# Router logits of four chunks on VectorE, with weight blocks streamed from memory, in a fused attention, gated MLP and mixture-of-experts kernel

### What is the reference?

```python
# retention-like attention: 4 batches, 8 heads, 576 positions, head size 64
ret = scale * (q @ k.T) * Dmat            # Dmat: gamma**(i-j) below the diagonal
x = (ret @ v)  ->  [2304 tokens, 512]
# gated MLP, d_ff = 1536
x = (sigmoid(x @ w_gate) * (x @ w_val)) @ w_out
# mixture of experts: 8 experts, top 2, F = 1024
logits = x @ w_gate2                       # [2304, 8]
noise_scale = log1p(exp(x @ w_noise))      # [2304, 8]
noisy = logits + noise_scale * noise
top2 = argpartition(-noisy, 2)[:, :2];  top2_w = softmax over the two
for each expert e: out[mask] += top2_w * (relu(x[mask] @ w1[e]) @ w2[e])
```

### What was edited?

- The turns and logits of chunks 1 to 4 (12 of 18 tiles) leave TensorE. VectorE computes each of the 16 columns of a tile by one `tensor_tensor_reduce` of `yt` with a copy of that column of the router weights, spread over all partitions (`wr_all`, 32 KiB a partition). The columns of the first two tiles stand after `x_rest` of the next chunk, those of the third tile ahead of the products of the next chunk's blocks 0 to 2 and in the router's first step. The router's steps begin one block later.
- To make the rows for `wr_all`, TensorE turns the router weights once (`turn_wr`), ScalarE copies and stores them, and SyncE loads them back, broadcast.
- `wr_all` takes the place of weight blocks 4 to 7. So blocks 4 to 11 in their split form are stored to memory by GpSimd's queue during attention (1 MiB each), and in chunks 2 to 5 SyncE streams them back into a ring of four, in the place of blocks 8 to 11. Blocks 0 to 3 are kept.
- The weights of blocks 3 to 11 are laid out and loaded by block of 128 columns instead of by 384.
- The first 384 rows of each expert's region are filled with pads ahead of the first scatter; the other 256 rows and the zeroing of the result follow that scatter.

```diff
+        wa_sb = Region(64 * KIB, 24 * KIB).place("wa_sb", [P, 4, KB, CH], F32R)
+        wb_sb = Region(88 * KIB, 72 * KIB).place("wb_sb", [P, FB - 3, 4, KB, P], F32R)
+        wr_all = Region(96 * KIB, RING_W * 8 * KIB).place("wr_all", [P, 2 * E, D])
 # SyncE
+            def load_block(f):
+                if f == 9:
+                    sp.wait_ge(attn_ready, 12)
+                for i in range(2):
+                    w = (w_gate, w_val)[i][:, P * f:P * f + P]
+                    sp.dma_start(wb_raw[:, f - 3, 2 + i, :, :], w.rearrange("(k p) f -> p k f", p=P)
+                                 ).then_inc(weight_in[f // 3], 16)
+            def stream(f):
+                sp.dma_start(wb_sb[:, FB - RING_W - 3 + f % RING_W, :, :, :].bitcast(F32).rearrange("p a k c -> p (a k c)"),
+                             w_split[f - HELD]).then_inc(streamed[f % RING_W], 16)
-            with sp.Fori(1, NCH) as c:
-                sp.wait_ge(val_ready, FB * c)
-                load_x(c)
+            sp.wait_ge(val_ready, FB)
+            load_x(1)
+            sp.wait_ge(split_stored, 16 * STREAMED)
+            sp.wait_ge(wr_rows_stored, 16)
+            sp.wait_ge(val_ready, FB + HELD + RING_W)
+            sp.dma_start(wr_all[:, :, :], r_rows.rearrange("(a e) d -> a e d", a=1).to_broadcast([P, 2 * E, D])
+                         ).then_inc(wr_all_in, 16)
+            with sp.Fori(0, NCH - 2) as i:
+                for f in range(HELD, HELD + RING_W):
+                    sp.wait_ge(val_ready, FB * i + FB + f + RING_W + 1)
+                    stream(f)
+                load_x(i + 2)
+                for f in range(HELD + RING_W, FB):
+                    sp.wait_ge(val_ready, FB * i + 2 * FB + f - RING_W + 1)
+                    stream(f)
 # TensorE
+            def turn_wr():
+                for k in range(KB):
+                    mm = pe.matmul(YT[0:2 * E, P * k:P * k + P], wr[:, k, :], ident, start=True, stop=True)
+                mm.then_inc(wr_rows_ready, 1)
+            def mlp(c, prev, turn=None, last=False):
+                streams = turn is not None
                 pe.wait_ge(x_lo_ready, c)
                 for f in range(FB):
+                    home = f + RING_W if streams and HELD <= f < HELD + RING_W else f
+                    if streams and f >= HELD:
+                        pe.wait_ge(streamed[f % RING_W], 32 * turn + 16 * (f // RING_W))
                     pe.wait_ge(sig_ready, FB * prev + FB + f - 1)
-                    gate(f)
+                    gate(f, home)
                     pe.wait_ge(h_ready, FB * prev + FB + f - 1)
-                    val(f)
-                    if f == 0:
+                    val(f, home)
+                    if not streams and f == 0:
                         turn_y(prev, 2)
-                    if f == 1:
+                    if not streams and f == 1:
                         logits(prev, 2)
-                    if f == 6:
+                    if f == (7 if streams else 6):
                         positions(prev)
 # output(): turns and logits of tiles 0 and 1 only where first or last
-                        if j and f == 3:
+                        if on_pe and j and f == 3:
                             turn_y(c, j - 1)
-                        if j and f == 9:
+                        if on_pe and j and f == 9:
                             logits(c, j - 1)
 # VectorE
+            def logits(c, turn, j, columns, first=False):
+                if 0 in columns:
+                    dve.wait_ge(y_copied, TJ * c + j + 1)
+                for e in columns:
+                    n = 2 * E * j + e
+                    if not first or n >= 2:
+                        dve.wait_ge(logit_step, 2 * E * TJ * turn + n - 1)
+                    spent = (yT[:, :, :].rearrange("p k t -> p (k t)"), bank[6][:, :])[n % 2]
+                    dve.tensor_tensor_reduce(spent, yt[:, j, 0:D], wr_all[:, e, :], 1.0, 0.0, ALU.mult, ALU.add,
+                                             lg[:, j, e:e + 1]).then_inc(logit_step, 1)
+            COLUMNS = (range(0, 5), range(5, 9), range(9, 13))
+            LAST_COLUMNS = range(13, 2 * E)
+            def mlp(c, prev, turn=None, last=False):
                 at = [0]
+                later = 2 if turn is None else 3
                 for f in range(FB):
+                    if turn is not None and f < 3:
+                        logits(prev, turn, TJ - 1, COLUMNS[f])
                     dve.wait_ge(sig_ready, FB * c + f + 1)
                     dve.wait_ge(val_ready, FB * c + f + 1)
                     tt(h_raw[:, f, :], bank[2 + f % 2][:, 0:CH], sig[f % 2][:, :], ALU.mult).then_inc(h_ready, 1)
                     if f:
                         h_rest(c, f - 1)
-                    if 2 <= f < 8:
-                        router(prev, f - 2, at)
+                    if later <= f < later + 6:
+                        router(prev, f - later, at, turn=turn)
                 h_rest(c, FB - 1)
                 if not last:
                     x_rest(c + 1)
+                    following = 0 if turn is None else turn + 1
+                    if turn is None:
+                        dve.wait_ge(wr_all_in, 16)
+                    logits(c, following, 0, range(2 * E), first=turn is None)
+                    logits(c, following, 1, range(2 * E))
 # GpSimd
+            def store_block(f):
+                pool.wait_ge(weight_lo_ready, 2 * f + 2)
+                pool.dma_start(w_split[f - HELD], wb_sb[:, f - 3, :, :, :].bitcast(F32).rearrange("p a k c -> p (a k c)")
+                               ).then_inc(split_stored, 16)
                 for f in REST_AFTER.get(u, ()):
                     weight_rest(f)
-            weight_rest(10)
-            weight_rest(11)
+                    if f >= HELD:
+                        store_block(f)
+            for f in (10, 11):
+                weight_rest(f)
+                store_block(f)
```

More of the change, by code:

```diff
@@ L43 @@
 OUT_ROWS = N + P
+HELD = 4
+RING_W = 4
+STREAMED = FB - HELD
 C_ID, C_TRI, C_ONE = 0, P, 2 * P
@@ L88, in program @@
         rows = nc.dram_tensor("rows_scratch", (E * REGION, ROW), F32, kind="Internal").ap()
+        r_rows = nc.dram_tensor("r_rows", (2 * E, D), F32, kind="Internal").ap()
+        w_split = nc.dram_tensor("w_split", (STREAMED, P, 4 * KB * P), F32, kind="Internal").ap()
         def sem(name):
@@ L145, in program @@
         x_hi, x_lo, x_raw = Region(52 * KIB, 12 * KIB).split("x", [P, KB, CH])
-        w_sb = Region(64 * KIB, 96 * KIB).place("w_sb", [P, 4, 4, KB, CH], F32R)
-        w_raw = nc.alloc_sbuf_tensor_at("w_raw", [P, 4, 4, KB, CH], F32, offset=base + 64 * KIB)
+        wa_sb = Region(64 * KIB, 24 * KIB).place("wa_sb", [P, 4, KB, CH], F32R)
+        wa_raw = nc.alloc_sbuf_tensor_at("wa_raw", [P, 4, KB, CH], F32, offset=base + 64 * KIB)
+        wb_sb = Region(88 * KIB, 72 * KIB).place("wb_sb", [P, FB - 3, 4, KB, P], F32R)
+        wb_raw = nc.alloc_sbuf_tensor_at("wb_raw", [P, FB - 3, 4, KB, P], F32, offset=base + 88 * KIB)
+        wr_all = Region(96 * KIB, RING_W * 8 * KIB).place("wr_all", [P, 2 * E, D])
         h_hi, h_lo, h_raw = Region(160 * KIB, 36 * KIB).split("h", [P, FB, CH])
@@ L222, in program @@
         weight_in = [sem(f"weight_in{g}") for g in range(4)]
+        split_stored = sem("split_stored")
+        streamed = [sem(f"streamed{i}") for i in range(RING_W)]
+        wr_rows_ready = sem("wr_rows_ready")
+        wr_rows_copied = sem("wr_rows_copied")
+        wr_rows_stored = sem("wr_rows_stored")
+        wr_all_in = sem("wr_all_in")
+        logit_step = sem("logit_step")
+        rest_filled = sem("rest_filled")
         wo_in = [sem(f"wo_in{i}") for i in range(4)]
@@ L331, in program, with weight @@
         HALF_DMAS = P // Q + 1
+        def weight(t, t_b, f, i):
+            return t[:, i, :, P * f:P * f + P] if f < 3 else t_b[:, f - 3, i, :, :]
         def rows_of(t):
@@ L391, in load_unit, with load_weight @@
                 sp.dma_start(kv_in[r][P - TAIL:P, 2 * NBLK, :], vt[b, hp]).then_inc(vt_dma[r], 16)
-            def load_weight(g, i):
-                if g == 3:
-                    sp.wait_ge(attn_ready, 12)
-                w = (w_gate, w_val)[i][:, CH * g:CH * g + CH]
-                sp.dma_start(w_raw[:, g, 2 + i, :, :], w.rearrange("(k p) f -> p k f", p=P)).then_inc(weight_in[g], 16)
+            def load_weight(i):
+                w = (w_gate, w_val)[i][:, 0:CH]
+                sp.dma_start(wa_raw[:, 2 + i, :, :], w.rearrange("(k p) f -> p k f", p=P)).then_inc(weight_in[0], 16)
+            def load_block(f):
+                if f == 9:
+                    sp.wait_ge(attn_ready, 12)
+                for i in range(2):
[5 more added lines that the diff above has]
+                             w_split[f - HELD]).then_inc(streamed[f % RING_W], 16)
             load_unit(0)
@@ L401, in _ @@
             load_unit(2)
-            load_weight(0, 0)
+            load_weight(0)
             load_unit(3)
-            load_weight(0, 1)
```

(147 more changed lines are left out.)

### Where does the old version spend its time?

How to read it: one execution, slowest core, us unless ns; L and a number is a source line. 1 busy time by engine, 2 the same in 40 slices (tenths; PEclk the granted TensorE clock), 3 DMA queues, 4 the chain that set the end, 5 groups by cost and what they waited for, 6 DMA issues and landing times.

```text
span 1002.4 us, 15402 instructions
## 1 busy us (share of the span) xinstructions
PE 980.8 (98%) x6140; PEld 906.0 (90%) x6140; DVE 389.6 (39%) x952; ACT 332.7 (33%) x572; POOL 180.0 (18%) x162
## 2 busy tenths in 40 slices
PE   6899999999999999999999999999999999999996
PEld 6899989989999998998998999889898989898994
DVE  4455331420411320320334566727272644536320
ACT  1332432411511511511423434424243433333320
POOL 3674340100010020020020311110202011111202
PEclk9999999999999999999999999999999999999998
DMA  9986489410020020020018178274635546351403
GB/s 323 363 265 236 162 232 314 140 64 0 1 94 0 0 95 0 0 95 0 1 65 283 66 138 240 57 209 98 187 81 129 144 116 157 106 136 23 115 11 41
DMA packets 74953, 119.89 MB, mean 120 GB/s; under 512 B 12112, under 2 KB 43088, under 8 KB 73744
## 3 DMA queue, kind: packets, MB, share of 16 engines
q1 hardware_dynamic: 58576, 78.62, 25.3%
q0 software_dynamic: 12432, 35.29, 14.7%
q10 hardware_dynamic: 3888, 5.19, 1.4%
HBM read 90.44 MB, written 41.33 MB: 131 GB/s over the span
## 4 chain that ended last, share of the span: by engine, by line
PE 96%; DMA 3%; issue 0%; SPq 0%; POOLq 0%; POOL 0%; ACT 0%
PE bank L519 29%; PE bank L521 29%; PE bank L520 29%; DMA kv_in<-vn 2%; PE bank L581 1%; PE bank L602 1%; PE bank L570 1%; PE bank L532 1%; PE bank L555 1%; DMA result<-y_out,idx 1%; PE bank L594 1%; PE bank L530 1%; PE bank L574 0%; POOLq L86 0%; PE bank L612 0%
## 5 line engine op out<-in xcount | busy, mean ns | idle before, releaser
L519 PE MATMUL bank<-x_hi,w_sb 128*128 128x384 f32 x576 | 194.8, 338 | 0.0
L521 PE MATMUL bank<-x_hi,w_sb 128*128 128x384 f32 x576 | 192.7, 334 | 0.0
L520 PE MATMUL bank<-x_lo,w_sb 128*128 128x384 f32 x576 | 192.6, 334 | 0.0
L1047 DVE TENSOR_TENSOR h_raw<-bank,sig 128x384 f32<-128x384 f32 x64 | 35.7, 558 | 239.6 <-PE bank L521 239.5
L1486 POOL DMA_INDIRECT result<-y_out,idx x40 | 63.6, 1590 | 358.1 <-ACT y_out L948 236.7
L1471 POOL DMA_INDIRECT rows_scratch<-yt,slot_i x36 | 38.6, 1072 | 396.1 <-DVE slot_i L1156 386.9
L520 PEld LDWEIGHTS bank<-x_lo,w_sb 128*128 128x128 f32 x576 | 108.2, 188 | 0.2
L519 PEld LDWEIGHTS bank<-x_hi,w_sb 128*128 128x128 f32 x576 | 108.2, 188 | 0.2
L521 PEld LDWEIGHTS bank<-x_hi,w_sb 128*128 128x128 f32 x576 | 108.1, 188 | 0.0
L519 PE MATMUL bank<-wo_hi,h_hi 128*128 128x512 f32 x216 | 86.5, 400 | 0.0
L519 PE MATMUL bank<-xa_hi,w_hi 128*128 128x384 f32 x256 | 85.8, 335 | 0.0
(11 more groups left out here) (157 smaller groups left out, 1803.4 us busy)
## 6 DMA issues: line engine op xcount, KB each, us to landing
w_in<-w SPq DMA_DIRECT2D x8, 2048.0 KB, 9.1
w_raw<-w SPq DMA_DIRECT2D x32, 512.0 KB, 6.9
rows_scratch<-pads POOLq DMA_DIRECT2D x8, 1290.0 KB, 24.8
xa_in<-rows_scratch SPq DMA_DIRECT2D x32, 192.0 KB, 7.3
result<-zeros POOLq DMA_DIRECT2D x1, 4864.0 KB, 49.8
qk_in<-qT SPq DMA_DIRECT2D x16, 288.0 KB, 5.1
qk_in<-kT SPq DMA_DIRECT2D x16, 288.0 KB, 6.0
kv_in<-kn SPq DMA_DIRECT2D x16, 256.0 KB, 5.8
```

The source lines that it names most:

```text
L519: pe.matmul(o, a_hi, b_hi, start=first, stop=False)
L520: pe.matmul(o, a_hi, b_lo, start=False, stop=False)
L521: return pe.matmul(o, a_lo, b_hi, start=False, stop=last)
L1047: return dve.tensor_tensor(o, a, b, op)
```

### What were the times without the change?

| | |
|---|---|
| median of three runs | 1004.11 us (1004.04 to 1004.62) |
| the profiled execution: its own time, its span | 1004.29 us, 1002.4 us |
| TensorE busy | 980.8 us (98%) |
| VectorE busy | 389.6 us (39%) |
| ScalarE busy | 332.7 us (33%) |
| GpSimd busy | 180.0 us (18%) |
| granted TensorE clock, mean | 0.996 of full speed |
| chain that ended last | TensorE 96%, DMA 3% |
| DMA | 119.89 MB, mean 120 GB/s |

### What was expected?

TensorE was taken to bound the kernel (96% of the chain of waits): 1004.1 - 18.7 (turns, logits) + 1.2 (turning router weights) + 6 (stall) + 1 (late loads) = 993.6, called 993 us; 985 to 1004 in 8 of 10 cases.

### Did it help?

Change in run time: +0.42%.

The changed kernel takes 1007.75 us (median; 1006.12 to 1011.75), against 1004.09 us before in the same runs: the ratio is 1.0042, 95% interval 1.0031 to 1.0053. It is slower by 3.7 us (0.4%, clear of the noise) where 993 us was forecast. Its runs also spread more (5.6 us against 1.1 us); the profiled executions, from which the rows are, took 1008.88 us after and 1004.29 us before.

A forecast was written before the change was run, and what follows sets the result against it.

The forecast's parts named there:

- x_lo moves up to about 300.1 us and the deadline to about 323: Between chunks: x's low part at about 300.1 us, TensorE needing the next chunk's first product by about 323 us.
- the room of 22.4 us: VectorE's time between x_lo and the deadline, set against 22.2 to 25.3 us of work, including 37 of 48 reductions.
- The added transfers: 8 MB of stores in attention, perhaps 1 us of late loads; streamed blocks, three blocks ahead of use, should hide.
- the 6 us of stall in the sum: TensorE waiting for VectorE's late first product: 1.5 us a chunk, 6 us in four chunks.
- The stall of chunks 3 to 5: Expected TensorE stall from VectorE's reductions ahead of the next chunk's first product: 1.5 us in each chunk.
- the middle price in that forecast: Price of one 128x512 reduction on VectorE, expected at 0.6 to 0.69 us; the slower case lay 0.45 us above the middle.
- the overlap of 0.08 us: On VectorE, neighbours' starts overlap by some 0.08 us, so a reduction costs less than the nearest form's 685 ns.
- The saving: Logits and turns of 12 of 18 tiles leave TensorE: 11.5 + 7.2 = 18.7 us, all on the path.
- The 1.2 us for turning the router weights: Added TensorE work, turning the router weights once: about 1.2 us, estimated as four products at twice a turn's rate.
- The 1 us for late loads in attention: 8 MB of added stores while attention already has DMA at 0.70: perhaps 1 us of late loads.
- The other side: Reductions take 1.1 us, 37 overrun by some 18 us a chunk, 72 us in four: about 1058 us; slower 0.19.

### Why was the prediction wrong?

**The main cause.** The change made the kernel 3.7 us slower because TensorE, which had waited nowhere in the chunks, now waits there for VectorE. By the idle time of its rows that is 17.4 us, counted from matmul start to matmul start 18.8 us, and it loses 1.4 us more to the lower clock after the longest wait; that eats the 15.4 us that it gains by leaving out turns and logits. For the profiled executions the sum is -15.4 + 18.8 + 1.4 = +4.8 us, measured +4.6 (1008.88 against 1004.29); the medians lie 3.7 us apart, and the waits of a shorter execution are not on record. Of the 17.4 us, 13.0 us fall in chunk 2. There x landed 21.2 us after its issue, because 9 MB of pads and zeros, moved behind the first scatter, and 4 MB of streamed weight blocks filled the DMA engines; and VectorE stood idle for it, with 37 columns of 0.61 us still to do ahead of the product that TensorE needed.

**Shown by the runs.** With the 16 columns of tile 0 put ahead of the low part of x, and no transfer moved, the changed kernel took 994.0 us instead of 1007.7, and the wait of 12.4 us fell to 2.6 us though x was as late as before. With pads and zeros back ahead of the first scatter it took 999.1 us (x of chunk 2 in 12.2 us); with x ahead of the streamed blocks 1000.6 us (x in 16.2 us in chunk 2, 4.6 us in the later ones). With all three it took 988.8 us, x of chunk 2 landed in 5.2 us and TensorE waited nowhere in chunks 2 to 5. So each of the two transfers makes x late by itself, and together they do more; and the order on VectorE makes most of the 13.0 us: with the 16 columns moved 3.6 us were left, 1.0 us of them TensorE's direct wait for x.

**The step that failed: "x_lo moves up to about 300.1 us and the deadline to about 323".** The prediction let the 37 columns of each chunk begin 11.9 us after the chunk's last val (300.1 less 288.2, if 300.1 is the end of x_lo, as the room of 22.4 us has it). That holds where x lands in the 4.4 us of the old trace: with x put ahead of the streamed blocks the columns of chunks 3 to 5 began after 11.8 us. In the changed kernel x landed in 21.2, 10.5, 9.0 and 8.7 us in chunks 2 to 5, and the columns began after 24.8, 14.2, 12.6 and 12.4 us. The added transfers were priced in attention only; of the streamed blocks it was asked whether they would come in time for their own use (they did, TensorE never waited for them), not what they would hold up; and the move of pads and zeros, which stands in the diff, had no term in the sum. The kernel before held the sign: its load of x for chunk 1 ran beside pads and zeros and took 15.7 us. Against the 6 us of stall in the sum, the waits cost 18.8 us and the clock 1.4 us, 14.2 us more.

**The stall of chunks 3 to 5 came out right by luck.** 1.5 us a chunk was forecast; these three had 2.6, 1.1 and 0.8 us, 4.4 us against 4.5. But the columns cost less than the middle price in that forecast: their records last 0.69 to 0.70 us and start 0.61 us apart, accumulator read included, at the low end of the range that was given (0.6 to 0.69 us); the overlap of 0.08 us that the forecast took off, though the rows it names do not show it, held. So 37 of them take 22.7 us, 0.3 us over the room of 22.4 us, and with x put ahead of the streamed blocks TensorE did wait only 0.23 us a chunk. The other 3.7 us of the 4.4 came of x, which landed 4 to 6 us late.

**The saving was too large by about 2 us.** 18.7 us of busy time less 1.2 us were counted; 15.4 us net came out in the kernel in which the chunks have no wait. A short matmul's busy time overlaps its neighbours': the matmul behind a turn starts 0.35 us after the turn's 0.60 us group began. The 1.2 us for turning the router weights held: the start of the first tile's logits moved from 145.47 to 146.68 us.

**The 1 us for late loads in attention did not come.** TensorE stayed busy from 50 to 100 us at a DMA share of 1.02. The terms put right give the profiled execution: 993.6 - 6 + 18.8 + 1.4 + 2.1 - 1 = 1008.9 us, measured 1008.88.

**The other side was named with the wrong cause.** The way to a slower kernel (1058 us) was put on a column of 1.1 us; a column cost 0.61 us, and what failed was when the columns could begin.

### What carries over to other kernels?

Work that is moved to an idle engine must be costed by when its inputs land and by what stands behind it in that engine's order, not by the idle time in sum: put what is ready ahead of what waits for a transfer (here one swap of two lines was worth 13.7 us). Follow every transfer that a diff moves to the window in which it now runs, and look there for a small load on which something hangs; the landing time of the old trace holds only if nothing new shares its engines, and a median of landing times hides the one load that did share them (here 15.7 us beside four of 4.4 us). Take the price of short matmuls from the shift of their neighbours' starts, not from their busy time.

### What did the runs show of the hardware?

- A load at the head of its queue is not served first: x, issued ahead of the streamed blocks, still took 16.2 us beside 9 MB in GpSimd's queue, against 4.6 us in the chunks without them. The Trainium skill says, in "DMA: Bandwidth & Descriptors" under "Queues, rings and completion order", that each DMA engine takes turns between the queues that have work for it. By that rule, the trace agrees in that x shares the engines; equal turns of two queues would make about 9 us of the 4.6 us (an estimate from that page's rule), and why it took 16.2 us was not tried.
- The clock's fall does not follow the length of the wait alone. It fell after waits of 12.4 us and 4.25 us (0.50 in the 4 us around the restart of the latter: the 1.2 GHz level), and even after 1.9 us (0.87, then 0.71 in the next 4 us, with the pads put back). Two waits of 2.57 us differ: the clock stayed at 1.00 after that in chunk 3 of the changed kernel, and fell (0.74, then 0.83) after that in chunk 2 with tile 0's columns ahead of the low part of x, where a wait of 1.0 us had ended 13 us before. At the lower level these matmuls start 0.32 us apart instead of 0.17.
- The kernel without waits in its chunks spread over 0.4 us and the changed one over 5.6 us. That the clock makes this spread was not tried; the mean granted clock was 0.989 in the shortest (1006.12 us) and in the longest execution (1011.75 us) alike.
- `tensor_tensor_reduce` runs as two records, the product with its sum (0.69 us at 512 columns, into SBUF or PSUM alike) and a read of the accumulator (0.09 to 0.15 us) that overlaps it, so the next column starts after 0.61 us.
